# Five weight blocks split during the attention instead of seven

## What was changed

`NEARLY` goes from 7 to 5, so GpSimd splits blocks 0 to 4 and the late path takes blocks 5 to 15. The late path's count `NL = NF - NEARLY` is 11 instead of 9. Step 0 and step 1 now split blocks 5 and 6, where they split none before. The wait for the end of the attention's last buffers stays at step 9.

```diff
-NEARLY = NPAIR - 1
+NEARLY = NPAIR - 3
...
                         elif k == 3:
                             act.wait_ge(s_pv, NQ // 2)
-                        elif k == NL - 1:
+                        elif k == NL - 2:
                             act.wait_ge(s_iw, LOAD * NHEAD)
                             act.wait_ge(s_xl, NPAIR)
```

## What the kernel has to compute

```python
mask = q_bucket[:, :, :, None] == k_bucket[:, :, None, :]
scores = where(mask, scale * q @ k.T, -1e9)      # 2 x 8 heads, 768 tokens, 64 wide
x = softmax(scores) @ v                          # -> 1536 x 512
h = x @ w_in                                     # first mixture: 512 x 2048
g = h * tanh(softplus(h))
x = g @ w_out                                    # 2048 x 512
h = x @ w_in2                                    # second: 512 x 1024
ln = layernorm(h * softmax(h)) * g_ln
out = ln @ w_out2                                # 1024 x 512
```

## The kernel as it stood

| what | value |
|---|---|
| median of three runs | 625.8 us |
| profiled execution | 625.04 us, span 623.2 us |
| PE busy | 614.6 us (99%) |
| DVE, ACT, POOL busy | 449.1, 392.5, 205.8 us |
| granted TensorE clock | 0.999 |
| one split of a weight block on GpSimd, low part (x7) | 2.41 us |
| late block: high on ScalarE, low on VectorE (x9) | 1.05 and 1.22 us |
| load of 512 KB into `w_raw`, issue to landing | 4.2 us median of all, 3.3 us between 226 and 246 us |

### Profiler output for the unedited kernel

One profiled execution on the slowest core, in us unless ns is written; L12 is line 12 of the kernel. 1 busy time (PEld: TensorE's weight loads), 2 busy tenths in 40 slices (PEclk: granted clock), 3 DMA queues, 4 the chain that ended last, 5 costly groups with the idle time before them and its releaser, 6 DMA issues.

```text
span 623.2 us, 10326 instructions
## 1 busy us (share of the span) xinstructions
PE 614.6 (99%) x3370; PEld 537.3 (86%) x3370; DVE 449.1 (72%) x846; ACT 392.5 (63%) x732; POOL 205.8 (33%) x186
## 2 busy tenths in 40 slices
PE   8899999999999999999999999999999999999997
PEld 5899999999999988888888888888888888888886
DVE  6799999998989968976565555676666676746562
ACT  6788979898988856664454444565555355545452
POOL 7449788898877710000000000000000032323330
PEclk9999999999999999999999999999999999999999
DMA  6676878877787222320000000011110023231321
GB/s 189 179 181 152 211 191 213 195 183 181 173 212 168 58 77 73 102 85 18 0 1 0 1 0 2 17 52 52 51 52 17 1 67 95 63 97 51 82 70 52
DMA packets 48596, 57.07 MB, mean 92 GB/s; under 512 B 29920, under 2 KB 33072, under 8 KB 48560
## 3 DMA queue, kind: packets, MB, share of 16 engines
q1 hardware_dynamic: 48272, 56.56, 35.1%
q10 hardware_dynamic: 288, 0.06, 0.1%
HBM read 25.29 MB, written 3.19 MB: 46 GB/s over the span
## 4 chain that ended last, share of the span: by engine, by line
PE 97%; DVE 1%; issue 1%; ACT 0%; SPq 0%; DMA 0%; POOL 0%; POOLq 0%
PE pv_out L948 11%; PE out L1362 11%; PE h L390 10%; PE probs_t L925 10%; PE acc L1169 7%; PE acc L1171 7%; PE acc L1170 7%; PE h L371 7%; PE h L373 7%; PE h L372 7%; PE scores L909 5%; PE scores L910 5%; PE probs_t L958 1%; PE probs_t L884 1%; PE probs_t L885 1%
## 5 line engine op out<-in xcount | busy, mean ns | idle before, releaser
L818 DVE TENSOR_TENSOR pt_lo<-probs_t,pt_hi 128x512 fp32r<-128x512 f32 x144 | 94.3, 682 | 21.8 <-ACT pt_hi L710 21.4
L1214 POOL TENSOR_TENSOR st<-st 128x1 f32<-128x1 f32 x12 | 10.0, 832 | 284.4 <-DVE st L1309 284.4
L1046 ACT ACTIVATE u_sb<-h 128x512 f32<-128x512 f32 x48 | 28.7, 598 | 112.4 <-PE h L373 112.4
L710 ACT ACTIVATE pt_hi<-probs_t 128x512 fp32r<-128x512 f32 x144 | 80.1, 593 | 27.2 <-PE probs_t L925 27.2
L812 DVE TENSOR_SCALAR_CACHE_REDUCE held<-scores 128x768 f32<-128x768 f32 x96 | 90.9, 948 | 3.8 <-PE scores L910 3.8
L694 ACT ACTIVATE probs<-held,nmax 128x768 f32<-128x768 f32 x96 | 89.9, 936 | 4.2 <-DVE held L812 4.0
L948 PE MATMUL pv_out<-pt_hi,v_hl 128*128 128x256 f32 x288 | 75.3, 296 | 0.0
L948 PE MATMUL pv_out<-pt_lo,v_hl 128*128 128x256 f32 x288 | 71.5, 282 | 0.0
L925 PE MATMUL probs_t<-id_sb,probs 128*128 128x128 f32 x576 | 70.7, 272 | 0.1
L1124 DVE TENSOR_SCALAR u_sb<-u_sb 128x512 f32<-128x512 f32 x48 | 20.5, 426 | 66.5 <-ACT u_sb L1046 66.4
L909 PE MATMUL scores<-k_hl,q_hh 128*128 128x384 f32 x192 | 65.0, 338 | 3.1 <-DMA k_hm<-marks 2.1
(11 more groups left out here) (135 smaller groups left out, 1499.3 us busy)
## 6 DMA issues: line engine op xcount, KB each, us to landing
w_raw<-in_w SPq DMA_DIRECT2D x16, 512.0 KB, 4.2
q_hh<-qk_hi SPq DMA_DIRECT2D x31, 192.0 KB, 4.7
qk_raw<-in_qk_t SPq DMA_DIRECT2D x15, 384.0 KB, 5.1
w_raw<-in_w SPq DMA_DIRECT2D x16, 256.0 KB, 2.6
v_raw<-in_v SPq DMA_DIRECT2D x16, 192.0 KB, 3.7
k_hm<-qk_hi SPq DMA_DIRECT2D x16, 192.0 KB, 5.4
moved<-pv_sb SPq DMA_DIRECT2D x16, 192.0 KB, 4.2
inv_all<-inv_rows SPq DMA_DIRECT2D x16, 192.0 KB, 4.5
```

Source lines behind the costliest of these rows:

```text
L818: nc.vector.tensor_tensor(blocks(pt_lo, jj, g), bankful(g), blocks(pt_hi, jj, g), ALU.subtract).then_inc(s_pl[g], 1)
```

## On the chip

Change in run time: +0.62%.

The changed kernel took 629.95 us (median of six runs, 629.48 to 631.66) against 626.08 us before (six runs): a ratio of 1.0062, 95% interval 1.0046 to 1.0078, so 3.9 us slower. Its profiled execution took 629.97 us with a span of 628.2 us; the profiled one of before took 625.04 us with a span of 623.2 us, 4.9 us less.

The account below looks back on a forecast made before the run. The prediction took TensorE to bound the kernel nearly everywhere, with no gain from GpSimd's removed splits. A late weight load at the handover added 1.3 us to 625.8, giving 627.1 us, range 625.4 to 628.6.

Parts of the forecast that it names:

- TensorE bounds the kernel, and nothing comes back from GpSimd: Whole kernel: TensorE busy 614.6 of 623.2 us; removing GpSimd's two attention splits, about 3.5 us each, gives back nothing.
- The added splits fit beside TensorE's steps: Mixture's first chunk: TensorE's step takes about 5.45 us, VectorE's work about 4.4 us, so two added splits fit on average.
- The handover has no slack, and a load issued behind the last pv move sits on its path: First down matmul: any delay is paid in full; block 7's late load starts the split 1.0 to 1.6 us later.
- It lands at about 235.8 to 236.4 with 3.3 us of flight and some sharing: Handover: block 7's load, issued at 232.5 behind the last pv move, lands then, delaying step 2's split past 234.84.
- Later steps move along by the same amount: After the handover: later steps shift by the split's delay and nothing gives it back, 625.8 + 1.3 = 627.1 us.
- The way to the other side: Late attention: less shared work and two loads fewer quicken TensorE's neighbours, hiding the handover's delay, for 625.0 us.

Follow-up runs that it names:

- the first four experiments: Edits of the changed kernel: splits one step later, 625.71 us; six early blocks, 626.27; block 7's load ahead of last pv wait, 626.19; ahead of pv move, 627.79.

## Afterwards

### Why the prediction was wrong

The time was to be 627.1 us, within 625.4 to 628.6, and no difference beyond 0.5% was given 91%. It came to 629.95 us, 3.9 us (0.62%) slower than before. The main cause is one weight load that was issued only after the attention: of the 4.9 us between the two profiles, 3.1 us are TensorE's longer wait for the first g_lo (the low part of g) behind this load, and 1.6 us are the matmuls that ran at half rate after that wait.

- **TensorE bounds the kernel, and nothing comes back from GpSimd: right.** TensorE is busy 616.4 of 628.2 us. GpSimd's busy time fell by 6.9 us, and TensorE reached the mixture's first matmul at 221.79 us instead of 221.62.
- **The added splits fit beside TensorE's steps: right.** With all eleven late splits kept and each done one step later, the kernel took 625.71 us, a ratio of 0.9994 (0.9978 to 1.0010) to the one before.
- **The handover has no slack, and a load issued behind the last pv move sits on its path: right, and this is the main cause of the loss.** In step 2 ScalarE's program has the split of a weight block ahead of g_hi. Before, that block lay in SBUF; now it is loaded only after the attention. Issued at 232.72, it was split from 238.13 on, and TensorE waited 3.3 us for g_lo instead of 0.2 us. With that load alone issued 1.9 us earlier (at 230.83; it flew 4.58 us) the wait was 0.6 us and the kernel took 626.19 us, a ratio of 1.0007 (0.9991 to 1.0023). With one block moved instead of two, so that a resident block is due in step 2, it took 626.27 us.
- **"It lands at about 235.8 to 236.4 with 3.3 us of flight and some sharing": the term that failed in size.** The load flew 5.39 us, to 238.11. The 3.3 us were the median of loads that flew alone or well behind another transfer; this one is issued 0.5 us behind a 192 KB move. Sharing was given at most 0.6 us, and the flight came to 2.1 us over the 3.3. Part of that is sharing: 15 of the load's 16 reports of completion had been sent by 235.92. The greater part is the sixteenth, sent at 237.50. One of the 16 DMA engines had meanwhile fetched 16 KB of instructions (234.38 to 235.93). With the next weight load held back until this one had landed the kernel took 629.70 us, and the load flew 5.45 us: a fetch at 235.88 to 236.80, and the sixteenth report at 237.21 against 235.88 for the other fifteen. So the next load is not to blame. In the run with TensorE's wait filled the fetch lay early (232.83 to 234.04), and the load flew 4.5 us in the same order. An estimate from these three: the landing came 0.4 to 0.7 us behind the last report, so without a late one the flight would have been 3.6 to 4.1 us, and the landing close to where the prediction had it. With the order of the two transfers turned round, and no fetch before 236.43, the load flew 4.70 us and the kernel took 627.79 us; there it shared nearly its whole flight with the move, issued 0.4 us behind it. That the fetch holds the late part back is read from the times; no run moved it, so it is likely and not shown.
- **"Later steps move along by the same amount": this step was missing a term.** A wait was taken to cost its own length. After 3.3 us of idling TensorE's granted clock went from 2.4 to 1.2 GHz, and the matmuls took 0.43 us each instead of 0.23 us up to 244.40: 1.6 us more. A wait of 2.1 us, in the kernel with the two transfers turned round, left the clock up. With 13 spare matmuls of 0.227 us in the wait, the clock stayed at 2.4 GHz and the kernel took 627.94 us, 2.0 us less than the change; in that profile the load also flew 0.9 us less, so not all of the 2.0 us is the clock's. In all eleven runs of the two kernels whose profiles show a wait of 3.3 us, the mean granted clock was 0.997 or less; it was 1.000 in six of the ten with the wait filled. The Trainium skill, "TensorE: Matmul & The Clock Gate", Part 1, says that a gate passes half of the pulses after TensorE has been idle and all of them after it has been busy; the two levels of this trace, 1.00 before the wait and 0.50 at 241 us, agree.
- **The way to the other side: did not happen.** Nothing in the late attention ran quicker for the lighter GpSimd and the two loads less: the mixture's first matmul started 0.2 us later, not earlier.

By rows of the profiled runs: 3.1 us more wait, 0.2 us that came up before the handover, and 1.6 us at the lower clock make 4.9 us, the difference of the spans (623.24 and 628.17). The medians differ by 3.9 us because the profiled run of before, 625.04 us, was 1.0 us under its median.

### What to carry to other kernels

Moving work from an engine with spare time to others with spare time can still cost, if it changes which of the prefetched blocks the next stage asks for first; count the blocks that are resident at the handover and look up, in program order, what each in-order engine does ahead of the link that the bounding engine waits for. Price a load at a busy moment by the flights of loads issued right behind another transfer, not by the median of quiet ones: the 4.1 to 4.7 us of the loads in the attention were the nearer rows. Look, too, for instruction fetches (queue q8) near such a load: one late part of sixteen holds the whole landing. A wait of TensorE as long as the 3.3 us here may have to be priced twice, once for itself and once for half-rate matmuls behind it; here that was 3.1 and 1.6 us. A wait of 2.1 us at the same place cost only itself.

### What the runs showed of the hardware

One late part of sixteen can hold a landing. In the kernel with block 8's load held back, all but one of the 192 data packets of the move and the load had started by 235.9 us, and 31 of their 32 reports of completion. One engine then spent 0.92 us on a fetch of 16 KB of instructions (235.88 to 236.80), the last data packet started at 236.78, the last report at 237.21, and ScalarE went on at 237.92 us. The Trainium skill, "DMA: Bandwidth & Descriptors", section "Queues, rings and completion order", says that the increment that reports a transfer lands only after every earlier write from that DMA engine, across its queues. The trace agrees as far as it goes: the last report came behind the fetch and the last data packet. It doesn't name the engine of a packet, so that all three ran on one is inferred from the times.

The same kernel can lose some 2 us early on. Of the runs of the kernel before that went with the first four experiments, 17 lie at 624.9 to 626.2 us with a mean granted clock of 0.999 or more, and 12 at 626.4 to 628.3 us with 0.996 or 0.997. The profile of the kernel with six early blocks, at 628.59 us, happens to be of the upper part, and shows where its clock was lost. Its stretches, with the columns as above:

```profile
20.00:25.00 5.00, 2.32 (x14) 2.17 (x15) 2.74 (x6) 2.57 (x6) 3.04 (x3) 1.00 0.22 61
25.00:30.00 5.00, 5.00 (x29) 4.91 (x28) 3.30 (x8) 2.96 (x6) 0.00 (x0) 0.66 0.98 237
```

In the first of these TensorE was busy 2.32 us, against 2.89 us in the same stretch of the profile of before. Its wait for the second head's marks was 2.3 us there and 2.1 us in the profile of before, and it ended 0.9 us later (24.32 against 23.41 us). Then the granted clock was 0.66 on average over 5 us, where it was 1.00 in the profile of before, and twelve transposes took 2.56 instead of 1.31 us. A wait of 2.1 us at the handover left the clock up, one of 2.3 us here didn't; what decides it these rows don't show. This wait lies outside the change, and every profile of this study has it.
